# Two raw slots as one pair: the first expert product with w1 stationary

### What is the reference?

```python
# 1. attention with a decaying state, 4 batches x 8 heads x 768 tokens x 48
for t in range(S):
    cur = einsum('bhd,bhe->bhde', u * k[t], v[t])
    y[t] = einsum('bhd,bhde->bhe', r[t], state + cur)
    state = w * state + einsum('bhd,bhe->bhde', k[t], v[t])
# 2. x: 3072 tokens x 384, each token to one of 8 experts
logits = x @ w_gate + modality_bias[modality_id]
e_idx = argmax(logits)                 # gate_w = softmax(logits)[e_idx]
out[mask_e] = gate_w * (maximum(x[mask_e] @ w1[e], 0) @ w2[e])   # w1 384x1024, w2 1024x384
# 3. three products, maximum, one product
h = maximum(maximum(x @ w1, x @ w2), x @ w3)                     # 384 -> 768
result = h @ w_out
```

### What was edited?

The two raw slots are turned into two PSUM banks and multiplied together: each 128x128 block of w1 is the stationary operand and the 256 rows of both slots stream, so that the result is feature-major and needs no second turn. Before, a block of rows was stationary and 512 columns of w1 streamed. The prefix matmuls stand ahead of the second slot's turn and of all raw products, not among the first of them. The index product stands behind six eighths of the first slot's output product. On VectorE the gates move from right behind the prefixes to behind `ob`, and the order of the experts (`turn_tab`, on which the SyncE queue's fills of spare rows wait) to behind the indices; the maxima of 11 of the last 12 tiles are taken before the last tile's; `x_lo(2, 0)` moves behind three operations of the table. The gate store on ScalarE and the two gate gathers on GpSimd come later. Two register loads of TensorE move ahead of slot 2's turn.

```diff
             for j in range(NEARLY):
                 gather_at(idx_i[:, j:j + 1], j, x_dram[0:NTE * P, :])
-            pool.wait_ge(idx_early, 2)
-            pool.wait_ge(gate_stored, 16)
-            for j in range(NEARLY):
-                y_tail(j, j, y_sb[:, j, :])
...
             for j in range(NEARLY, OPEN):
+                if j == OPEN - 1:
+                    pool.wait_ge(idx_early, 2)
+                    pool.wait_ge(gate_stored, 16)
+                    for k in range(NEARLY):
+                        y_tail(k, k, y_sb[:, k, :])
                 pool.wait_ge(xtr_done, j - 1)
                 gather_at(idx_i[:, j:j + 1], j % 2)
...
-            x_raw(0)
+            x_raw(0, XB)
             make_x(NT - 1)
+            x_raw(1, YB)
...
-            def turned_raw(j):
-                wait_from_first(act, ey_done, j)
-                for n in range(2):
-                    act.wait_ge(htr_done, j * 2 + n + 1)
-                    act.activation(hT[:, 4 * n:4 * n + 4, :].rearrange("p c t -> p (c t)"),
-                                   ps[:, HTB + n, :], ACT.Copy).then_inc(hhi, 1)
+            def relu_pair(q):
+                act.wait_ge(h_done, q + 1)
+                act.activation(hT[:, 2 * q:2 * q + 2, :].rearrange("p c t -> p (c t)"), ps[:, HB + q, :], ACT.Relu).then_inc(relu_done, 1)
...
             split_opening(range(W1_PIECES))
-            relu(0)
-            x_raw(1)
+            for q in range(2 * NEARLY):
+                relu_pair(q)
+            split_opening(range(W1_PIECES, PIECES))
             act.wait_ge(gate_ready, 1)
             act.dma_start(gate_dram.rearrange("(p t) o -> p (t o)", p=P), gate[:, :]).then_inc(gate_stored, 16)
-            turned_raw(0)
-            relu(1)
-            split_opening(range(W1_PIECES, PIECES))
-            gated(0)
-            store_y(0)
-            turned_raw(1)
             x_hi(2, 0)
-            gated(1)
-            store_y(1)
+            for j in range(NEARLY):
+                gated(j)
+                store_y(j)
...
             total = ps[:, PK, PKO:PKO + NT * E].rearrange("p (t e) -> p t e", t=NT)
-            gates()
...
             dve.tensor_copy(row_i[:, FRONT:NT], pos_i[:, FRONT:NT])
+            gates()
             dve.wait_ge(perm_done, 1)
...
-            x_lo(2, 0)
             link(dve.tensor_scalar(lastseg, order[:, E - 1:E], -1.0, None, ALU.add))
             link(dve.tensor_tensor(cmps, js, t_end.unsqueeze(1).to_broadcast([P, NIDX, E]), ALU.is_ge))
             link(dve.tensor_tensor(cmps, cmps, nonb, ALU.mult))
             link(dve.tensor_reduce(slotf[:, 0, :], cmps, AX_X, ALU.add))
+            x_lo(2, 0)
...
-            def hidden_raw(j, n, between=None):
-
-                pe.wait_ge(xhi, j + 1)
+            def hidden_pair(f):
                 for k in range(KD):
-                    if between and k == KD - 1:
-                        between()
                     pe.wait_ge(stage_in[k], 16)
-                    last = pe.matmul(ps[:, HB + n, :], xT[:, j, k, :], stage[:, k, n * BIG:(n + 1) * BIG],
-                                     start=(k == 0), stop=(k == KD - 1))
-                last.then_inc(h_done, 1)
...
+                    last = pe.matmul(ps[:, HB + f // 2, f % 2 * 2 * P:(f % 2 + 1) * 2 * P], stage[:, k, f * P:(f + 1) * P],
+                                     xT[:, :, k, :], start=(k == 0), stop=(k == KD - 1))
+                return last
...
-            hidden_raw(0, 0, prefixes)
-            hidden_raw(0, 1)
-            slot_x(1, 1, 1)
-            turn_raw(0)
-            hidden_raw(1, 0)
-            hidden_raw(1, 1)
-            out_raw(0, range(KF1)).then_inc(ey_done, 1)
+            pe.wait_ge(onehot_ready, 2)
+            turned_onehot = onehot.rearrange("p t n e -> p t (n e)")[:, :, bass.ds(start, E)]
+            pe.matmul(ps[:, PR, 0:NT * E], later_b, turned_onehot, start=True, stop=True)
+            pe.matmul(ps[:, PK, PKO:PKO + NT * E], ones_b, turned_onehot, start=True, stop=True).then_inc(prefix_done, 1)
+            slot_x(1, 1, 1, YB)
+            pe.wait_ge(xhi, NEARLY)
+            for f in range(KF1):
+                if f == KF1 - 2:
+                    pe.wait_ge(x_ready, NT)
+                last = hidden_pair(f)
+                if f % 2:
+                    last.then_inc(h_done, 1)
+            out_raw(0, range(KF1 - 2))
             pe.wait_ge(oa_ready, 1)
...
             last.then_inc(perm_done, 1)
-            turn_raw(1)
+            out_raw(0, range(KF1 - 2, KF1)).then_inc(ey_done, 1)
+            out_raw(1, range(KF1 - 2))
             pe.wait_ge(seg_ready, 1)
             turned = pe.value_load(seg2[0:1, 0:1], min_val=0, max_val=1)
-            out_raw(1, range(KF1 - 2))
-            pe.wait_ge(xhi, 2)
+            n_experts = pe.value_load(turn_tab[0:1, E:E + 1], min_val=1, max_val=E)
+            spar_last = pe.value_load(turn_tab[0:1, E + 1:E + 2], min_val=0, max_val=1)
             slot_x(2, 0, 2)
             out_raw(1, range(KF1 - 2, KF1)).then_inc(ey_done, 1)
...
             pe.wait_ge(tab_ready, 1)
-            n_experts = pe.value_load(turn_tab[0:1, E:E + 1], min_val=1, max_val=E)
-            spar_last = pe.value_load(tab[0:1, T_MISC, 4:5], min_val=0, max_val=1)
+            pe.wait_ge(ey_copied, NEARLY)
             n_last = slots(pe, slot)
```

More of the change, by code:

```diff
@@ L254, in attention_moe_kernel @@
         start_i = sb("start_i", [P, 1], I32)
-        turn_tab = sb("turn_tab", [P, E + 1], I32)
+        turn_tab = sb("turn_tab", [P, E + 2], I32)
         tab = sb("tab", [P, 5, NIDX], I32)
@@ L269, in attention_moe_kernel @@
         xT = take_xh("xT", [P, 2, KD, P], 0)
-        hT = take_xh("hT", [P, KF1, P], 4 * KD * P)
+        hT = take_xh("hT", [P, KF1, NEARLY * P], 4 * KD * P)
         used[0] = 0
@@ L827, in _, with x_raw @@
             make_x(NT - 2)
-            def x_raw(j):
+            def x_raw(j, bank):
                 act.wait_ge(xtr_done, j + 1)
-                act.activation(xT[:, j].rearrange("p c t -> p (c t)"), ps[:, XB, 0:DM], ACT.Copy).then_inc(xhi, 1)
+                act.activation(xT[:, j].rearrange("p c t -> p (c t)"), ps[:, bank, 0:DM], ACT.Copy).then_inc(xhi, 1)
             copy_part(NT - 1, CB - 1)
-            x_raw(0)
+            x_raw(0, XB)
             make_x(NT - 1)
+            x_raw(1, YB)
             for n in (2, 1):
@@ L931, in gated @@
                 act.wait_ge(gate_in[j], 16)
-                act.activation(y_sb[:, j, 0:DM], ps[:, YB, 0:DM], ACT.Copy, scale=gate_s[:, j:j + 1]).then_inc(ey_copied, 1)
+                act.activation(y_sb[:, j, 0:DM], ps[:, YB if j == 0 else HTB, 0:DM], ACT.Copy, scale=gate_s[:, j:j + 1]).then_inc(ey_copied, 1)
             def store_y(j):
@@ L1136, in tile @@
                     opening_columns(CB)
+                if static and i == NT - 1:
+                    dve.wait_ge(lg_ready, NT - 1)
+                    maxima(NTE, NT - 1)
             def maxima(lo, hi):
@@ L1219, in _ @@
             dve.wait_ge(lg_ready, NT)
-            maxima(NTE, NT)
+            maxima(NT - 1, NT)
             for n in range(2):
@@ L1228, in _ @@
             dve.engine_nop().then_inc(hlo, 2 * NEARLY)
+            dve.engine_nop().then_inc(hhi, 2 * NEARLY)
+            dve.engine_nop().then_inc(htr_done, 2 * NEARLY)
             dve.wait_ge(onehot_ready, 2)
@@ L1273, in _ @@
             dve.tensor_tensor(t_ex, t_end, t_ex, ALU.subtract)
[L1274 to L1279, removed]
             link(dve.tensor_tensor(posf, total, incl, ALU.subtract))
@@ L1342, in _ @@
             dve.tensor_scalar(idx_g[:, NEARLY:], idxf[:, 2, NEARLY:], 0.0, None, ALU.max).then_inc(idx_ready, 1)
+            dve.tensor_copy(turn_tab[:, E:E + 1], order[:, E - 1:E])
+            link(dve.tensor_tensor(cmpt, iota_s[:, 0:E].unsqueeze(2).to_broadcast([P, E, E]),
+                                   order.unsqueeze(1).to_broadcast([P, E, E]), ALU.is_ge))
+            link(dve.tensor_reduce(slotf[:, 1, 0:E], cmpt, AX_X, ALU.add))
+            link(dve.tensor_scalar(turn_tab[:, 0:E], slotf[:, 1, 0:E], start_f, None, ALU.add))
+            dve.tensor_scalar(turn_tab[:, 0:E], turn_tab[:, 0:E], E - 1, None, ALU.bitwise_and).then_inc(turns_ready, 1)
+            link(dve.tensor_scalar(turn_tab[:, E + 1:E + 2], order[:, E - 1:E], -1.0, None, ALU.add))
+            dve.tensor_scalar(turn_tab[:, E + 1:E + 2], turn_tab[:, E + 1:E + 2], 1, None, ALU.bitwise_and)
             dve.tensor_scalar(seg2[:, :], t_end[:, 0:1], float(NEARLY), None, ALU.is_le).then_inc(seg_ready, 1)
@@ L1370, in _ @@
             dve.tensor_scalar(tab[:, T_MISC, 3:4], t_end[:, E - 1:E], -1.0, None, ALU.add)
-            dve.tensor_copy(tab[:, T_MISC, 4:5], lastseg)
             link(dve.tensor_copy(tab[:, T_MISC, 0:1], t_end[:, E - 1:E]))
-            dve.tensor_scalar(tab[:, T_MISC, 4:5], tab[:, T_MISC, 4:5], 1, None, ALU.bitwise_and)
             link(dve.tensor_scalar(tab[:, T_MISC, 2:4], tab[:, T_MISC, 2:4], 1, None, ALU.arith_shift_right))
@@ L1571, in _, with slot_x @@
```

(21 more changed lines are left out.)

### What does the profiler show before the change?

The page is one execution under the profiler, slowest core; times in us unless marked ns, Lnnn a source line. Parts: engine busy times, 40 slices in busy tenths (PEclk is TensorE's granted clock), DMA queues, the critical chain, the costliest instruction groups (busy, mean ns, idle before and its releaser), DMA issues.

```text
span 701.1 us, 14746 instructions
## 1 busy us (share of the span) xinstructions
PE 666.6 (95%) x4620; PEld 574.4 (82%) x4621; DVE 288.0 (41%) x572; ACT 255.2 (36%) x570; POOL 268.7 (38%) x368
## 2 busy tenths in 40 slices
PE   2989998998999999999999999999999999999998
PEld 1868777467899998899999888988988988888887
DVE  8999899686433324433322232022022122131120
ACT  7768885533533334532323222121221221221221
POOL 6888981214322222233432063332342332332320
PEclk9999999999999999999999999999999999999999
DMA  8998898345522223522211000100100110110101
GB/s 220 260 250 225 234 277 312 107 121 199 163 67 67 64 60 90 191 67 81 69 50 44 25 24 23 46 22 23 46 23 23 45 34 11 45 34 19 38 0 46
DMA packets 28615, 65.66 MB, mean 94 GB/s; under 512 B 5297, under 2 KB 17330, under 8 KB 28562
## 3 DMA queue, kind: packets, MB, share of 16 engines
q1 hardware_dynamic: 16944, 40.56, 20.0%
q0 software_dynamic: 5568, 14.58, 7.2%
q10 hardware_dynamic: 6050, 9.86, 4.3%
HBM read 48.44 MB, written 16.55 MB: 93 GB/s over the span
## 4 chain that ended last, share of the span: by engine, by line
PE 80%; DVE 6%; issue 3%; ACT 2%; DMA 1%; POOL 0%; DVEq 0%; ACTq 0%; POOLq 0%
PE ps L1584 70%; PE ps L1608 3%; DVE aT L1063 1%; ACT aT L774 1%; PE ps L1479 1%; PE ps L1575 1%; PE ps L1627 1%; PE ps L1509 1%; PE ps L1697 1%; PE ps L1519 1%; DMA xg<-x_rows,idx_i 1%; DVE ob L1298 0%; DVE bonus L1055 0%; DVE state L1078 0%; PE ps L1504 0%
## 5 line engine op out<-in xcount | busy, mean ns | idle before, releaser
L1441 DVE TENSOR_TENSOR max<-ps,max 128x512 f32<-128x512 f32 x36 | 24.9, 691 | 175.2 <-PE ps L1584 172.4
L725 POOL TENSOR_TENSOR h2l<-max,h2h 128x512 fp32r<-128x512 f32 x36 | 46.4, 1291 | 98.9 <-ACT h2h L980 98.8
L774 ACT ACTIVATE aT<-ident,bonus 128x128 f32<-128x128 f32 x192 | 58.8, 389 | 24.3 <-DVE bonus L1055 24.2
L885 ACT ACTIVATE hTh<-ps 128x512 fp32r<-128x512 f32 x48 | 26.1, 596 | 111.3 <-PE ps L1608 56.9
L1584 PE MATMUL ps<-y0h,minw_hi 128*128 128x512 f32 x162 | 65.1, 402 | 0.0
L1584 PE MATMUL ps<-w2h,hTh 128*128 x192 | 64.7, 337 | 0.0
L1584 PE MATMUL ps<-w2h,hTl 128*128 x192 | 64.5, 336 | 0.0
L1584 PE MATMUL ps<-w2l,hTh 128*128 x192 | 64.3, 335 | 0.0
L1584 PE MATMUL ps<-y0h,minw_lo 128*128 128x512 f32 x162 | 64.2, 396 | 0.0
L1584 PE MATMUL ps<-y1h,minw_hi 128*128 128x512 f32 x162 | 63.9, 394 | 0.0
L1584 PE MATMUL ps<-y0l,minw_hi 128*128 128x512 f32 x162 | 63.3, 391 | 0.0
(11 more groups left out here) (267 smaller groups left out, 1397.0 us busy)
## 6 DMA issues: line engine op xcount, KB each, us to landing
rkv_sb<-in_rkv SPq DMA_DIRECT2D x24, 576.0 KB, 5.4
rkT<-in_rk_turned SPq DMA_DIRECT2D x48, 192.0 KB, 5.3
y_rows<-y_sb ACTq DMA_DIRECT2D x25, 192.5 KB, 3.5
stage<-in_w SPq DMA_DIRECT2D x9, 512.0 KB, 5.5
x_rows<-x_sb SPq DMA_DIRECT2D x18, 192.0 KB, 4.0
m_raw<-in_m_in ACTq DMA_DIRECT2D x9, 384.0 KB, 3.5
stage<-in_w SPq DMA_DIRECT2D x4, 576.0 KB, 3.9
y_rows<-masks SPq DMA_DIRECT2D x10, 192.5 KB, 4.5
```

The costliest lines, as they stand in the source:

```text
L725: pool.tensor_tensor(h2l[:, f, :], max2[:, f % 2, :], h2h[:, f, :].bitcast(F32), ALU.subtract).then_inc(h2lo, 1)
L774: last = act.activation(aT[:, c % 3, n, a * P:(a + 1) * P], ident[:, :], ACT.Copy, scale=bonus[:, c % 2, h:h + 1])
L885: act.activation(hTh[:, 4 * n:4 * n + 4, :].rearrange("p c t -> p (c t)"), ps[:, HTB + n, :], ACT.Copy).then_inc(hhi, 1)
L1441: dve.tensor_tensor(max1[:, f % 2, :], ps[:, MB + 3 * (f % 2) + 1, :], max0[:, f % 2, :], ALU.max).then_inc(m1_done, 1)
```

### How fast was the old version?

| | before |
|---|---|
| time, median of 3 | 702.7 us |
| the profiled execution's own time / its span | 702.92 / 701.1 us |
| TensorE (PE) busy | 666.6 us, 95% |
| VectorE (DVE) busy | 288.0 us, 41% |
| ScalarE (ACT) busy | 255.2 us, 36% |
| GpSimd (POOL) busy | 268.7 us, 38% |
| granted TensorE clock, mean | 0.995 |
| chain that ended last | PE 80%, DVE 6%, issue 3%, ACT 2%, DMA 1% |

### What was predicted before the run?

TensorE was taken to bound the kernel except between 125 and 166 us, where VectorE's routing work does. A first loop turn 2 to 2.5 us earlier, plus 0.5 us of clock, summed to about 2.8 us: 699.9 us, range 698.0 to 702.3.

### Faster or slower?

Change in run time: +0.56%.

The kernel became slower: 709.1 us (median of 20 runs, 705.6 to 714.4) against 704.9 us for the one before in the same sets (20 runs, 702.0 to 709.5). The ratio is 1.0056, with a 95% interval of 1.0037 to 1.0075, so about 4 us of 705.

What follows compares the result with a forecast made beforehand.

Steps and rivals of the forecast that it cites:

- That TensorE would carry any delay or gain of this stretch to the end: Behind 166 us TensorE is busy almost without a gap, so the whole gain should last to the end of the span.
- That the prefixes, the gates and the order would leave VectorE's path to the index columns: In VectorE's routing work: prefixes wait for one-hots alone, gates (0.9 us) and order (1.0 us) leave; `ob` ends near 141.5 us, not 145.6.
- That the index product would end 1.7 us earlier: On TensorE, behind the pair and six output chunks (4.1 us): the index product ends near 144.3 us for 146.0.
- The pair was to start 2.3 us after the first raw turn: On TensorE, the joint product of the two raw slots was to start from about 128.6 us.
- the pair was to last 10.7 us: On TensorE, the pair streams as many columns as before, 24 x 256 for 12 x 512, so lasts about 10.7 us.
- That the slot loop's first turn would come 2 to 2.5 us earlier: At the slot loop's head: VectorE's table ready about 2.2 us earlier, some register loads already paid, first turn 2 to 2.5 us earlier.
- That part of the slow clock behind the gap would go: Behind the loop's head: smaller gaps remove up to 1.4 us of the 2.8 us at a clock of 0.50; 0.5 counted.
- The way to no gain: Late fills collide with gathers of slots 2 to 4; late gate store and gathers make ScalarE hold the third slot's relu.
- Its price: The cost put on the way to no gain: two to three microseconds, ending at 702.5 us.

### Why was the prediction wrong?

The main cause of the slowdown: the change lets the ten fills of spare rows (192.5 KB each) start 153.9 us into the profile, 1.5 us behind the index list, and lets the two gathers of the raw slots' gates be issued at 157.4 and 160.2 us, into the same traffic. The first gather landed 8.02 us after its issue, while the DMA engines were 90% busy. ScalarE held the two gated copies until then, slot 2's relu stood behind them, and TensorE waited 4.0 us for it at the head of the slot loop. With the experts' order put back, and with it the early release of the fills, the copy started 2.6 us after the gather's issue and the kernel stood at 0.9975 of the one before, not 1.0056; with the fills then held back again and nothing else changed it rose to 1.0026, and the gather took 6.9 us.

The wait is not all of it. Between the first turn of raw slot 0 and slot 3's first product, TensorE was idle for 7.5 us after the change and 5.0 before, and busy for 34.3 us and 31.9, at a mean granted clock of 0.87 and 0.99: some 2.5 of the 4.8 us lost there are waiting, and 2.3 are longer work. The lower clock accounts for that: TensorE worked at half clock for about 8.7 us of this stretch and not at all before, which by estimate costs half of it, 4.4 us, and the turns that the change removes give 2.2 back. In the timed runs too the mean clock was lower, 0.985 against 0.990 for the kernel before.

The step of the prediction that failed: its sum took nothing for the wait for the gates, as the loop was to wait last for VectorE's table. TensorE waited there 4.0 us for a relu behind the late gates. And the earlier index product that the sum counted on did not come: it ended 0.9 us later, as the pair ran its first part at half clock.

Point by point:

- **That TensorE would carry any delay or gain of this stretch to the end** held here. The stretch from the first raw turn to slot 3's first product grew by 4.8 us, and the time from that turn to the end of the span by 4.9 us; the timed runs show about 4 us. It isn't a rule: with the gates put back, 3.4 us were gained in the stretch and only 2.0 were left at the end, as TensorE's clock fell to half again near 181 us.
- **That the prefixes, the gates and the order would leave VectorE's path to the index columns** held in its size: from the first turn of raw slot 0, `ob` was ready after 16.0 us, and after 19.3 before, so 3.3 us earlier of the 4.1 forecast.
- **That the index product would end 1.7 us earlier** failed. It ended 20.6 us after the first raw turn, against 19.7 before: 0.9 us later. VectorE sat idle for 3.8 us until it was done, because TensorE came late with the pair. Two terms were mis-sized. The pair was to start 2.3 us after the first raw turn and started after 3.4, because the second slot's turn now waits behind the prefixes and the product waits for both copies, and because these short matmuls ran at half clock (the second slot's turn took 0.90 us; the first, at a full clock, 0.55). And the pair was to last 10.7 us, as the same columns had before, but took 12.6: its last three quarters streamed at that rate, 2.6 us a quarter, while the first took 4.8 us at a clock of 0.59. The clock had fallen from 1.00 to 0.50 near 131.6 us, 0.5 us behind the first turn. TensorE's work up to there was that of the kernel before, whose clock stayed at 1.00 until near 162.7 us; so in this profile the new order of TensorE's work, which begins behind that point, isn't the cause. What is, no run shows. With gates and fills put back the clock fell only as the pair began, and the pair still took 12.3 us, so this is not a matter of the late gates and fills either.
- **That the slot loop's first turn would come 2 to 2.5 us earlier** failed, by the wait above: it came 38.4 us after the first raw turn, against 34.6 before, so 3.8 us later. The forecast counted the table on VectorE as the last thing that the loop waits for. In the changed kernel the table was ready near 164.4 us and the turn started at 169.6.
- **That part of the slow clock behind the gap would go** failed: the longer gap kept it. The turn took 1.94 us where it had taken 1.07, and slot 3's product began at a clock of 0.50, as before.
- **The way to no gain** was named in its parts: the fills colliding with the gathers of slots 2 to 4, and late gate gathers by which ScalarE holds slot 2's relu. What it didn't say is that the fills would hinder the gate gathers themselves. Its price failed: it was put at two to three microseconds, which would have ended at 702.5 us, no slower than before. Two things were missing. The first gate gather took 8.0 us beside the fills; the late ones without fills beside them took 2.2 to 3.1. That such traffic slows these gathers could be read before the change: its two gate gathers ran beside the same fills and took 3.2 and 5.5 us, and nobody waited for them. And the gain that this price was taken from was not there, since the pair had already used it up.

The two moves work together. Measured in the stretch from the first raw turn to slot 3's first product, with the pair in place: 36.1 us with gates, experts' order and fills early, 37.7 with only the gates late, 38.4 with only the order and the fills late, 41.8 with all late. Alone they cost 1.5 and 2.3 us, together 5.6. The timed runs have the same shape: 0.9980, 0.9975, 1.0007 and 1.0056 of the kernel before. With the gates early nobody waits for a gather in the fills' traffic. With only the copies' wait taken away, and all transfers left in place, the kernel stood at 1.0006 of the one before.

The Trainium skill, DMA: Bandwidth & Descriptors, section "Queues, rings and completion order", says that each DMA engine takes turns between the queues that it has work for, a packet at a time; by that rule a small transfer on a queue of its own shares them with a large one on another. The trace fits that, though it doesn't show the turns: the gates' first gather on GpSimd's queue took 8.0 us beside SyncE's fills and 2.5 us without them. It also had slot 3's gather ahead of it on its own queue, which landed at 159.4 us, 2.0 us after the gates' gather was issued; the other 6.0 us came behind that. It landed at 165.42 us, between the last two fills (164.95 and 165.81). Which of these made it last so long, no run here shows.

What stays open: the pair with TensorE's new order, freed of both waits, was worth 1.0 us to the end of the span in one profile, and its ratio of 0.9980 (0.9951 to 1.0008) is not clear of 1. And with the fills early and the order still late, the profile gave 4.1 us back but the timed runs only 1.3, with an interval too wide to decide: how much the order's own late place costs stays open. Why the clock is lower in some kernels and executions stays open too. Each stretch is one execution, and how much it varies between executions of one kernel wasn't measured; the attention tiles ahead of it differ by up to 4.9 us between the profiles, as much as the whole effect.

### What carries over to other kernels?

When a change moves a release (a flag, a small table) to a later place because nothing on the critical engine needs it, list all that it releases on other queues, and look at what will be in flight there then. A bulk transfer whose result is wanted much later should be issued into a quiet stretch, away from any small gather that somebody waits for. An in-order engine passes a wait on: ahead of a small, late result, put nothing behind it in that engine's order that the critical engine needs next.

### What did the runs show of the hardware that was not expected?

- A gather of 128 gates landed 2.5 us after its issue with the DMA engines 3% busy, and 6.9, 8.0 and 9.5 us after it, in three kernels, at 74%, 90% and 95%.
- The granted clock fell to half near 131.6 us in the changed kernel, while TensorE worked on short turns, and stayed there for most of the first 4.8 us of an unbroken stream. In all seven profiles with the pair it fell between 0.5 and 3.2 us behind the first raw turn; in the one profile of the kernel before it was 1.00 there.
- After waits of 1.9 us (copies without the gate) and 2.25 us (gates put back), slot 2's product ran partly at half clock, 6.0 us for 18 matmuls; after a wait of 1.8 us (changed kernel) and of 2.25 us (fills early, experts' order late) it ran at full clock, in 4.4 us. A wait of the same length did not always cost the clock.
